# The last tile gets an ending of its own: the loop stops one tile short and tests tiles in pairs

## The edit

The loop of `walk_c` now runs a step only for tiles below the last live one, and the test for the odd tile of a pair is nested inside the one for the even tile. The last live tile's work, and what its step did for the tiles before it, stands in `ending`, on each engine. That ending leaves out what the step did for tiles that don't exist: `xt`, `gate_max`, `gate_exp`, `turn_x` on VectorE and ScalarE, `gather` and `quads_x` on GpSimd, and the split of a next expert's first matrix. In ScalarE's ending `high_r(t - 1)` stands before `quads_r(t)`, and TensorE's `hidden` of the last tile takes its expert as a constant.

```diff
-        def walk_c(eng, last, step, final=None, begin=2):
-            def live(t):
-                with eng.If(last >= (t + -LEAST).i):
-                    step(t)
+        def walk_c(eng, last, step, final, begin=2):
             for t in range(begin, 6):
                 step(At(0, t))
             with eng.Fori(3, NTILE // 2) as n:
-                live(At(n, 0))
-                live(At(n, 1))
-            if final:
-                with eng.If(last % 2 == 0):
-                    final(At(last // 2 + LEAST // 2, 0))
-                with eng.Else():
-                    final(At(last // 2 + LEAST // 2, 1))
+                even, odd = At(n, 0), At(n, 1)
+                with eng.If(last >= (even + (1 - LEAST)).i):
+                    step(even)
+                    with eng.If(last >= (odd + (1 - LEAST)).i):
+                        step(odd)
+            with eng.If(last % 2 == 0):
+                final(At(last // 2 + LEAST // 2, 0))
+            with eng.Else():
+                final(At(last // 2 + LEAST // 2, 1))
...
+        def split_last(eng, pieces, t, e_next):
+            with eng.If(e_next >= 1):
+                if eng is nc.scalar:
+                    eng.wait_ge(out_ps_s, t.i - 1)
+                pieces(1, e_next)
...
             def ending(t):                                   # GpSimd
+                scatter(t + -2)
                 scatter(t + -1)
                 scatter(t)
-                pool.wait_ge(x_quads_s, (t + (4 - ROWS_BY_PE)).i * QUADS * 16)
+                pool.wait_ge(x_quads_s, (t + (3 - ROWS_BY_PE)).i * QUADS * 16)
...
+            def ending(t):                                   # ScalarE
+                e_next = tile_info(act, 1, t + -1)
+                relu(t)
+                high_r(t + -1)
+                quads_r(t)
+                split_last(act, pieces, t, e_next)
+                high_r(t)
+
+            walk_c(act, last, step_c, ending)
-            walk_c(act, last, step_c, high_r)
...
             def ending(t):                                   # VectorE
+                turn_r(t + -1)
+                e_next = tile_info(dve, 1, t + -1)
+                low_r(t + -1)
+                result(t + -2)
+                gate_value(t)
+                split_last(dve, pieces, t, e_next)
                 turn_r(t)
                 low_r(t)
                 result(t + -1)
...
-            def hidden(t, chunks):
-                e = 0 if isinstance(t.i, int) and t.i < FIRST else tile_info(pe, 0, t)
+            def hidden(t, chunks, e=None):
+                if e is None:
+                    e = 0 if isinstance(t.i, int) and t.i < FIRST else tile_info(pe, 0, t)
...
             def ending(t):                                   # TensorE
+                hidden(t, range(KD), e=E - 1)
+                expert_out(t + -2)
                 expert_out(t + -1)
                 expert_out(t, e=E - 1)
```

## What the kernel has to compute

```python
def _moe2_ref(x, w_gate, w_output_gate, w1, w2):
    ...
    for e in range(E):
        mask = e_idx == e
        if not mask.any():
            continue
        h = np.maximum(x[mask] @ w1[e], 0.0)      # 512 -> 1024
        ye = h @ w2[e]                            # 1024 -> 512
        out[mask] = gate_w[mask, None] * eom[mask, e, None] * ye
```

## The kernel as it stood

| what | value |
|---|---|
| time, median of 3 runs | 705.1 us (704.96 to 705.47) |
| profiled execution, its own time | 702.37 us |
| span in the profile | 700.7 us |
| TensorE matmul busy | 671.7 us, 96% |
| VectorE busy | 498.5 us, 71% |
| ScalarE busy | 350.5 us, 50% |
| GpSimd busy | 239.4 us, 34% |
| TensorE matmuls 128x512 of the expert stage | 464 + 464 + 232 + 232 |

### Its profile

One profiled execution on the slowest core, in us unless ns is written; L12 is line 12 of the kernel. 1 busy time (PEld: TensorE's weight loads), 2 busy tenths in 40 slices (PEclk: granted clock), 3 DMA queues, 4 the chain that ended last, 5 costly groups with the idle time before them and its releaser, 6 DMA issues.

```text
span 700.7 us, 16487 instructions
## 1 busy us (share of the span) xinstructions
PE 671.7 (96%) x5070; PEld 576.7 (82%) x5071; DVE 498.5 (71%) x804; ACT 350.5 (50%) x783; POOL 239.4 (34%) x490
## 2 busy tenths in 40 slices
PE   7788999999999999999999979999999999999987
PEld 7577889889989989989988768888888888788865
DVE  5877798888888888887826648546766667675452
ACT  3654666656656666664525525234444546363220
POOL 3211434544511111121211443545344444444533
PEclk9999999999999999999999999999999999999998
DMA  8916897787676677542245588954979797955331
GB/s 313 341 32 141 230 247 184 194 219 207 164 192 150 158 187 166 147 137 74 62 143 177 172 253 231 234 132 128 270 209 288 197 274 194 272 117 124 86 92 54
DMA packets 69366, 125.97 MB, mean 180 GB/s; under 512 B 10574, under 2 KB 43598, under 8 KB 69200
## 3 DMA queue, kind: packets, MB, share of 16 engines
q1 hardware_dynamic: 43872, 84.62, 44.2%
q0 software_dynamic: 9616, 24.33, 11.6%
q10 hardware_dynamic: 15840, 16.52, 10.7%
HBM read 74.05 MB, written 14.09 MB: 126 GB/s over the span
## 4 chain that ended last, share of the span: by engine, by line
PE 79%; DVE 7%; DMA 4%; issue 4%; ACT 3%; ACTq 1%; SPq 1%; POOL 0%; DVEq 0%; POOLq 0%
PE banks L1428 71%; PE banks L1464 3%; PE banks L1446 2%; DMA r_quads<-r_sb 1%; ACT prob L722 1%; DMA q_sb<-q_t 1%; DMA x_quads<-xs 1%; DVE hmax L1053 1%; ACTq L833 1%; DVE banks L1041 1%; DVE uT_lo L1036 1%; PE banks L1579 1%; DMA u_quads<-u_sb 1%; DMA prob_quads<-prob 0%; ACT rT_hi L844 0%
## 5 line engine op out<-in xcount | busy, mean ns | idle before, releaser
L1428 PE MATMUL banks<-slots_hi_lo,rT_hi 128*128 128x512 f32 x464 | 144.6, 393 | 2.5 <-DVE rT_lo L1240 2.4
L1428 PE MATMUL banks<-slots_hi_lo,xsT_hi 128*128 128x512 f32 x464 | 124.9, 391 | 5.8 <-issue 3.9
L1428 PEld LDWEIGHTS banks<-slots_hi_lo,xsT_hi 128*128 128x128 f32 x464 | 86.4, 188 | 25.9 <-issue 8.4
L1428 PEld LDWEIGHTS banks<-slots_hi_lo,rT_hi 128*128 128x128 f32 x464 | 87.6, 190 | 21.8 <-issue 3.2
L1428 PE MATMUL banks<-slots_hi_lo,rT_lo 128*128 128x512 f32 x232 | 91.0, 392 | 0.0
L1428 PE MATMUL banks<-wout_hi,uT_hi 128*128 128x264 f32 x384 | 81.3, 293 | 2.5 <-DVE probT L1032 1.3
L643 POOL DMA_DIRECT2D x_quads<-xs x112 | 63.5, 572 | 45.1 <-DMA xs<-x_rows,rows_now 36.1
L1428 PE MATMUL banks<-wout_hi,uT_lo 128*128 128x264 f32 x384 | 77.9, 284 | 0.0
L1428 PE MATMUL banks<-wout_lo,uT_hi 128*128 128x264 f32 x384 | 77.8, 284 | 0.0
L1428 PE MATMUL banks<-slots_hi_lo,xsT_lo 128*128 128x512 f32 x232 | 71.4, 389 | 0.0
L1240 DVE TENSOR_TENSOR rT_lo<-banks,rT_hi 128x1024 fp32r<-128x1024 f32 x29 | 35.5, 1224 | 50.4 <-ACT rT_hi L844 48.2
(11 more groups left out here) (183 smaller groups left out, 1236.3 us busy)
## 6 DMA issues: line engine op xcount, KB each, us to landing
raw_w<-experts SPq DMA_DIRECT2D x56, 512.0 KB, 5.0
r_quads<-r_sb ACTq DMA_DIRECT2D x104, 128.0 KB
u_quads<-u_sb SPq DMA_DIRECT2D x88, 128.0 KB, 3.4
v_sb<-v_win SPq DMA_DIRECT2D x24, 384.0 KB, 5.0
k_sb<-k_win SPq DMA_DIRECT2D x22, 384.0 KB, 4.0
prob_quads<-prob SPq DMA_DIRECT2D x63, 128.0 KB, 3.8
x_quads<-xs POOLq DMA_DIRECT2D x112, 64.0 KB
x_rows<-x SPq DMA_DIRECT2D x24, 264.0 KB, 2.1
```

The lines of the kernel that those rows point to most:

```text
L1428: ins = mm(o, lhs, rhs(part, k, n), start=(k == first and lhs is not None and part == 0 and parts == (0, 1)), stop=(k == final and parts = ...
```

## A guess before measuring

TensorE was taken to bound the stage, idle at its dead tests before the ending; -0.9 us of gap and -1.6 us of clock summed to -2.5 us, giving 702.6 us, range 701.6 to 704.6.

## Measured

Run time went down by 0.86%.

| | before | after |
|---|---|---|
| time, median of 5 runs | 705.1 us (702.89 to 707.16) | 699.54 us (699.38 to 700.15) |
| ratio, 95% interval | | 0.9914 (0.9892 to 0.9936) |
| span in the profile | 700.7 us | 697.8 us |
| VectorE busy | 498.5 us | 495.8 us |
| GpSimd busy | 239.4 us | 235.2 us |

The kernel is 5.6 us faster; by the interval, 4.5 to 7.6 us. The forecast was 2.5 us. TensorE's busy time, 671.7 us, is the same in both profiles, but that is a coincidence of two differences: ahead of the ending the changed kernel's is 1.9 us more (649.47 against 647.58), in the ending 1.9 us less (22.20 against 24.13). One figure for the kernel is to be put right first: `hidden` is 24 matmuls a tile, like `expert_out`, and not 48 (696 of each in the profile, for 29 tiles).

A forecast was written before the change was run, and what follows sets the result against it.

The forecast's parts named there:

- first step: Ahead of expert_out(27): TensorE stands idle 2.37 us with its operand already made, walking five dead tests.
- TensorE stands idle although its operand was made earlier; it is walking five dead tests.: Between expert_out(26) and expert_out(27): TensorE's 2.37 us of idle time is put down to its own dead tests.
- The skipped rows of dead tiles carry none of it.: Dead tiles' work left out brings none of the 2.5 us, being off TensorE's path except as part of VectorE's chain.
- The change drops two tests, 0.7 us less idle time on TensorE.: TensorE's walk to the ending: two dropped tests, 0.34 us apart, save 0.7 us.
- A gap of about 1.5 us will stand ahead of hidden(28).: TensorE's walk, moved ahead of hidden(28), was estimated to leave a 1.5 us gap in place of 2.37 us.
- The sum: -0.9 us of gap, -1.6 us of clock, as full speed will hold.: TensorE's ending: a shorter gap and expert_out(27) no longer slowed by the clock's fall, together -2.5 us.
- the clock's term: expert_out(27): took 7.4 us at the fallen clock against 5.75 at full speed; 1.6 us to be regained.
- The term of the gap: TensorE's idle time in the ending shrinks to an estimated 1.5 us: -0.9 us.
- both chains must get shorter: rT_lo(28) is ready only as expert_out(27) ends, so TensorE's and VectorE's chains must both shorten to move the end.
- VectorE's walk now lies beside TensorE's products, and rT_lo(28) is ready at about 687.0.: VectorE's ending: turn_r(28) no longer waits behind turn_x(30) and the tests, so rT_lo(28) comes at about 687.0 us.
- After it, result and scatter are as before.: Behind expert_out(28): the rest of the kernel, result and scatter, is unchanged.

## Review

### Why the prediction was wrong

The measured gain is 5.6 us where 2.5 were forecast, and the forecast erred in its first step, not in a size. Tile 28 is the last live one; `hidden` and `expert_out` are TensorE's two products of a tile, and rT_lo, made by VectorE, is the operand of `expert_out` that is ready last. "The mark" is the start of hidden(28), from which both kernels are measured.

**TensorE stands idle although its operand was made earlier; it is walking five dead tests.** Wrong, and the main cause of the outcome lies here. The main cause is that VectorE and ScalarE delivered the low parts of tiles 27 and 28 late, and now deliver them 3.0 and 4.2 us sooner: rT_lo(27) 9.80 us after the mark instead of 12.79, rT_lo(28) 16.58 instead of 20.81. expert_out(28) started 16.68 us after it instead of 20.86. The row of the idle time in the kernel before named the releaser (rT_lo), and the VectorE instruction that made it ended at 681.88, 1.7 us after expert_out(26) had ended; the one of the same name that ended earlier, at 671.01, belonged to tile 26. TensorE had taken its last dead test at 678.3, 1.8 us before it ran dry. With TensorE's part of the change alone the kernel took 705.92 us, ratio 1.0011 (0.9983 to 1.0039). With everything but TensorE's part it took 700.64 us, ratio 0.9924 (0.9894 to 0.9953).

**"The skipped rows of dead tiles carry none of it."** Wrong; the preparation of dead tiles (work for tiles behind the last live one) carries the largest part. The forecast did allow that they stood in VectorE's chain, but gave that no term of its own. In the kernel before, VectorE waited 3.51 us for the `xsT_hi` of tile 29, which does not exist, before it turned r(27). With that preparation alone put back into the changed kernel, expert_out(28) started 1.92 us later. With ScalarE's four DMA issues alone put back ahead of `high_r(27)`, an order that the forecast did not speak of, it started 1.32 us later.

**The change drops two tests, 0.7 us less idle time on TensorE.** Tests do cost that order of time, but on another engine. With a test for each tile again (six dead ones in place of three), VectorE's walk took 3.29 us instead of 2.46 and expert_out(28) started 0.75 us later, while TensorE had no idle time ahead of hidden(28) with three dead tests or with six. Only with TensorE's old walk behind expert_out(26), and the operand there in time, did its five tests and the load of the expert's number behind them show, as 0.62 us. Undone one at a time, the four parts (dead tiles' preparation, order of ScalarE's calls, nested tests, TensorE's part) cost 1.92, 1.32, 0.75 and 0.59 us, 4.6 in all, where together they bring 4.2. That they add up to more says that they overlap; what GpSimd's part brings was not measured alone.

The Trainium skill, "TensorE: Matmul & The Clock Gate", section "Architectural detail: the array is 16× 32×32, not 1× 128×128", gives TensorE's queue as 64 deep and those of ScalarE, VectorE and GpSimd as 8. That fits an engine that works off queued products while its sequencer walks tests, as TensorE did in the kernel before (last dead test at 678.3, products until 680.14), but no run here varies a queue.

**A gap of about 1.5 us will stand ahead of hidden(28).** None stands there. The forecast had expert_out(28) start at 687.4 on the old kernel's time scale, 18.3 us after the mark; of the 1.6 us that this is too late, the gap makes 1.5.

**The sum: -0.9 us of gap, -1.6 us of clock, as full speed will hold.** Full speed held: the granted clock was 1.00 from the mark to the end, where it was 0.94 before. On TensorE's own chain the clock's term had the right size: from the start of expert_out(27) to that of expert_out(28) it took 5.80 us instead of 7.44, 1.6 less. The term of the gap was the one too small: expert_out(27) started 2.5 us sooner after the mark, not 0.9, as no gap was left. But neither term is worth anything while rT_lo(28) stays late. In the run with TensorE's part alone the clock held through expert_out(27), and expert_out(28) started 20.91 us after the mark all the same; the saved 1.6 us had become idle time (1.89 us). The forecast was right that both chains must get shorter.

**VectorE's walk now lies beside TensorE's products, and rT_lo(28) is ready at about 687.0.** The mechanism is right. The forecast time is 17.9 us after the mark, the measured one 16.58. The forecast did not count that VectorE no longer waits for tile 29; with that wait back, rT_lo(28) was ready 18.50 us after the mark.

**"After it, result and scatter are as before."** Right: 10.75 us from the start of expert_out(28) to the end before, 10.68 after.

What stays open is the difference between 4.25 us in the ending and 5.6 us in the timed medians. Clock falls elsewhere change from execution to execution (next section but one), and one behind the second idle time, which the changed kernel no longer has, would cost another 1.6 us; its share in the timed runs was not measured. The changed kernel was timed five times, on one occasion.

### What to carry to other kernels

An idle time whose row names a releaser is checked against the end of that very instruction, with its tile number, before it is put down to tests or branches. Tests leave rows of their own, under the line of the test, and these say when the engine's sequencer took them. A loop that prepares the next item also prepares one that does not exist; in its last pass that work can stand ahead of the only work that is still needed, because each engine keeps its program order. Where two chains meet within 0.1 us, time gained on one of them alone is worth nothing, so the sum is taken along each chain and the later one counts.

### What the runs showed of the hardware

TensorE's granted clock fell to 0.50, which is 1.2 GHz, behind idle times of 2.37 and 2.38 us in the two profiles of the kernel before; it held at 1.00 behind one of 2.23 us with TensorE's part alone, and fell in that same execution behind the next, of 1.89 us. So idle times of nearly equal length had different results. It fell elsewhere too, behind 2.48 us of idle time in the run with the dead tile's preparation:

```profile
606.71 1.18 PE L1453 MATMUL banks<-slots_hi_lo,xsT_hi 128*128 128x512 f32 x4 [2.48 <-DVE xsT_lo L1246]
```

```profile
606.00:608.00 2.00, 1.29 (x6) 1.08 (x7) 1.67 (x3) 0.72 (x4) 0.18 (x1) 0.99 1.18 232
608.00:610.00 2.00, 2.00 (x6) 1.61 (x5) 1.18 (x2) 0.79 (x1) 1.29 (x2) 0.50 0.96 299
610.00:612.00 2.00, 2.00 (x7) 1.53 (x6) 1.81 (x6) 0.00 (x0) 0.37 (x1) 0.66 0.79 278
```

In the stretch from 20 to 40 us the clock was 1.00 in the first profile of the kernel before and 0.86 in its second, the same kernel. The Trainium skill, "TensorE: Matmul & The Clock Gate", section "What's actually happening", says that one kernel shows different numbers of slow matmuls at its start from run to run; these profiles agree. The clock is a part of why the same kernel's times spread, 700.3 to 709.2 us over all timed runs of the kernel before. Of the 46 that were timed with the experiments, the three longest (708.5 to 709.2 us) have the lowest mean granted clock, 0.988, and the shortest (700.3) the highest, 0.998. It is not all: runs with 0.994 go from 701.2 to 707.3 us.

A dead test is cheap for TensorE and dear for VectorE in this loop. TensorE's sequencer ran 1.8 us ahead of its products when it took the last one, and six in a row ahead of hidden(28) left no idle time; VectorE, which needed the end of the walk to go on, was idle for 2.46 us over three of them and 3.29 us over six.
